# A new order of the ramp and the first chunk in a fused attention and MLP kernel

## The diff under test

- Loads: all keys and queries of the first sequence go ahead of w_in; four v tiles stand between its halves, with a semaphore for each pair; the taps and the next sequence's keys come last.
- The exponentials of step 2 go into the convolution's padded buffer (`prob_third`), and so need not wait for the transposes of step 0.
- The values of step 1 accumulate in dense bank 2, the others in bank 3 as before.
- The transposes of step 3 move from ahead of `up(0)` to behind its first tile, the scores of step 5 from behind it to between its sixth and seventh tile, and its maximum with them.
- Behind step 3 stand 13 down pieces instead of 6 (`SHARES`).
- Tiles 0 to 2 of w_out are split, high and low part, on VectorE ahead of `up(0)`; tiles 3 to 5 within it on ScalarE; two of them get their low part within it.
- The order of the splits of w_in on ScalarE and GpSimd follows. The two zero columns of the first chunk's h tiles are written once.

```diff
+        prob_third = h_pad[:, 0:2, 2:GW + 2].rearrange("p c (i n) -> p c i n", n=P)
...
+        OUT_EARLY = 3
...
-        x_acc = x_ps.rearrange("p (i t) -> p i t", i=PAIRS)
...
-        v_first = sem("v_first")
+        v_first = [sem(f"v_first{i}") for i in range(2)]
...
+        early_hi_out = sem("early_hi_out")
...
+        prob_first = sem("prob_first")
...
+        def x_acc(n):
+            return dense[:, 2 if n == 1 else 3, :].rearrange("p (i t) -> p i t", i=PAIRS)
+        def prob_halves(n):
+            return prob_third if n == 2 else prob[:, n % 2, :, :].rearrange("p (c i) n -> p c i n", c=2)
...
-        SHARES = [[6, 8, 9, 9], [13, 6, 5, 8], [13, 6, 5, 8], [13, 11, 8]]
+        SHARES = [[13, 6, 5, 8], [13, 6, 5, 8], [13, 6, 5, 8], [13, 11, 8]]
...
         def _(sp):
             def load_v(g):
...
-                loaded = v_first if g < V_EARLY else v_loaded[(g - V_EARLY) % 3]
+                loaded = v_first[g // 2] if g < V_EARLY else v_loaded[(g - V_EARLY) % 3]
...
-            load_v(0)
-            load_v(1)
+            load_steps(0, 6, NB, qk_last)
...
-            load_steps(0, 6, NB, qk_last)
+            for g in range(V_EARLY):
+                load_v(g)
+            sp.dma_start(raw_in[:, :, F // 2:F], w_in_t[:, :, F // 2:F]).then_inc(in_loaded[1], 16)
+            load_v(4)
...
-            load_v(2)
-            load_v(3)
-            load_v(4)
-            sp.dma_start(raw_in[:, :, F // 2:F], w_in_t[:, :, F // 2:F]).then_inc(in_loaded[1], 16)
...
-                pe.wait_ge(prob_done, n + 1)
+                if n:
+                    pe.wait_ge(prob_done, n)
+                else:
+                    pe.wait_ge(prob_first, 1)
                 for i in range(HEADS):
-                    last = nc.tensor.transpose(pt_ps[:, i // 4, i % 4 * P:(i % 4 + 1) * P], prob[:, n % 2, i, :],
-                                               ident[:, :])
+                    last = nc.tensor.transpose(pt_ps[:, i // 4, i % 4 * P:(i % 4 + 1) * P],
+                                               prob_halves(n)[:, i // 4, i % 4, :], ident[:, :])
...
             def values(n):
...
-                    pe.wait_ge(v_first, 16 * 2 * (n + 1))
+                    pe.wait_ge(v_first[n], 32)
...
                     for g in (2 * n - V_EARLY, 2 * n + 1 - V_EARLY):
...
-                if later(n):
-                    pe.wait_ge(x_lo, n)
+                if n == 0:
+                    pe.wait_ge(exp_half, 1)
+                elif n == 1:
+                    pe.wait_ge(exp_done, 3)
...
-                    pe.wait_ge(exp_half, 1)
+                    pe.wait_ge(x_lo, 1 if n == 2 else n)
...
                 for u in range(2):
                     for i in range(PAIRS):
                         for h in range(2):
...
-                            last = mm(x_acc[h * HD:(h + 1) * HD, i, u * WINDOW:(u + 1) * WINDOW],
+                            last = mm(x_acc(n)[h * HD:(h + 1) * HD, i, u * WINDOW:(u + 1) * WINDOW],
...
-                    elif f == 0:
-                        pe.wait_ge(exp_done, 3)
+                    if c == 0 and f == 1:
+                        transposes(RAMP)
+                    elif c == 0 and f == FT - 2:
+                        scores(RAMP + 2)
...
-            transposes(3)
             for c in range(NC - 1):
...
                 for n, share in zip(CYCLES[c], SHARES[c]):
-                    if n + 2 < DOUBLES:
+                    if RAMP < n < DOUBLES - 2:
...
         def _(act):
             def exponentials(n):
-                if later(n - 1):
-                    act.wait_ge(trans_done, n - 1)
+                read = {2: 0, 3: 2, 4: 1}.get(n, n - 1)
+                if later(read):
+                    act.wait_ge(trans_done, read)
...
                 for i in [*range(4, HEADS), *range(4)]:
-                    last = nc.scalar.activation(prob[:, n % 2, i, :], score_tile(n, i), ACT.Exp,
+                    last = nc.scalar.activation(prob_halves(n)[:, i // 4, i % 4, :], score_tile(n, i), ACT.Exp,
...
                 for src, dst in x_columns(n):
-                    last = nc.scalar.activation(xt[0][:, :, dst], x_acc[:, :, src], ACT.Copy)
+                    last = nc.scalar.activation(xt[0][:, :, dst], x_acc(n)[:, :, src], ACT.Copy)
...
-                    if c == 0 and 3 <= f < 7:
-                        split_out(f - 3)
+                    if c == 0 and f in (3, 5, 7):
+                        split_out(OUT_EARLY + (f - 3) // 2)
...
+            exponentials(2)
...
-            exponentials(2)
...
+            split_in(2)
...
-            for i in range(2, 6):
-                split_in(i)
+            split_in(3)
...
-            for i in range(6, 8):
+            for i in range(4, 8):
...
                     if n == RAMP:
-                        for t in range(4, FT):
+                        for t in range(FT - 2, FT):
...
                 for src, dst in x_columns(n):
-                    last = vec.tensor_tensor(xt[1][:, :, dst], x_acc[:, :, src], xt[0][:, :, dst].bitcast(F32),
+                    last = vec.tensor_tensor(xt[1][:, :, dst], x_acc(n)[:, :, src], xt[0][:, :, dst].bitcast(F32),
...
             def out_low(t):
-                dve.wait_ge(split_hi_out, t + 1)
+                if t < OUT_EARLY:
+                    dve.wait_ge(early_hi_out, t + 1)
+                else:
+                    dve.wait_ge(split_hi_out, t - OUT_EARLY + 1)
...
+            def out_high(t):
+                dve.wait_ge(out_loaded[0], 16)
+                vec.tensor_scalar(wout[0][:, t, :], raw_out(t), 1.0, None, ALU.mult).then_inc(early_hi_out, 1)
...
             def up(c):
...
                 for f in range(FT + 1):
+                    if c == 0 and f == FT - 1:
+                        softmax_maximum(RAMP + 2)
...
-                    elif c < NC - 1 and CYCLES[c][0] + 2 < DOUBLES:
+                    elif 0 < c < NC - 1 and CYCLES[c][0] + 2 < DOUBLES:
...
                     if f >= 2:
...
-                    if c == 0 and f in (6, 7):
-                        out_low(f - 6)
+                    if c == 0 and f in (5, 7):
+                        out_low(OUT_EARLY + (f - 5) // 2)
...
+            softmax_maximum(2)
...
-                              recip[:, 0, :].unsqueeze(2).to_broadcast([P, HEADS, P]), ALU.mult).then_inc(prob_done, 1)
-            softmax_maximum(2)
+                              recip[:, 0, :].unsqueeze(2).to_broadcast([P, HEADS, P]), ALU.mult
+                              ).then_inc(prob_first, 1)
+            softmax_maximum(3)
...
-            softmax_maximum(3)
...
+            copy_transposed(1)
...
-            copy_transposed(1)
...
+            copy_transposed(2)
...
-            copy_transposed(2)
...
+            for t in range(OUT_EARLY):
+                out_high(t)
+                out_low(t)
...
                     if n == RAMP:
-                        out_low(2)
-                        out_low(3)
+                        out_low(FT - 3)
...
                     if n == RAMP:
-                        for t in range(4, FT):
+                        for t in range(FT - 2, FT):
...
-            pl.memset(carry[:, :, :], 0.0).then_inc(carry_in, 3)
+            pl.memset(carry[:, :, :], 0.0).then_inc(carry_in, FT)
             def normalise(n):
...
-                p = prob[:, n % 2, :, :]
-                pl.tensor_tensor(p, p, recip[:, n % RING, :].unsqueeze(2).to_broadcast([P, HEADS, P]), ALU.mult
+                p = prob_halves(n)
+                r = recip[:, n % RING, :].rearrange("p (c i) -> p c i", c=2)
+                pl.tensor_tensor(p, p, r.unsqueeze(3).to_broadcast([P, 2, HEADS // 2, P]), ALU.mult
...
                 for f in range(FT):
...
-                    if n >= 3:
+                    if c:
...
-                        if c:
-                            pool.wait_ge(carry_out, n - FT + 1)
+                        pool.wait_ge(carry_out, n - FT + 1)
...
-            in_low(0)
...
-            in_low(1)
+            for i in range(4):
+                in_low(i)
...
-            for i in range(2, N_PIECES):
+            for i in range(4, N_PIECES):
...
             for c in range(NC - 1):
```

## The program it belongs to

```python
# q, k, v: (4, 8, 576, 64)
scores = q @ k.T / 8, kept where 0 <= row - col < 64
attn = softmax(scores);  x = (attn @ v) as (4, 576, 512)
h = relu(x @ w_in)                     # w_in 512 x 1024
conv = 3 taps of h along the sequence, per channel, zero padded
x2 = (h * sigmoid(conv)) @ w_out       # w_out 1024 x 512
h2 = relu(x2 @ w_in2)                  # w_in2 512 x 1024
u, g = h2[..., :512], h2[..., 512:];  g = (g - mean) / sqrt(var + 1e-6)
out = (u * (w_spatial @ g + b_spatial)) @ w_out2
```

## The kernel as it stood

| | before |
|---|---|
| time, median of 3 runs | 502.85 us |
| span of the profiled execution | 503.9 us |
| TensorE busy (share of the span) | 480.2 us (95%) |
| VectorE busy | 270.6 us (54%) |
| ScalarE busy | 250.8 us (50%) |
| GpSimd busy | 87.4 us (17%) |
| HBM traffic | 33.03 MB, mean 66 GB/s |
| chain of work that ended last, share of TensorE | 83% |

### Its profile

The page is one execution under the profiler, slowest core; times in us unless marked ns, Lnnn a source line. Parts: engine busy times, 40 slices in busy tenths (PEclk is TensorE's granted clock), DMA queues, the critical chain, the costliest instruction groups (busy, mean ns, idle before and its releaser), DMA issues.

```text
span 503.9 us, 9327 instructions
## 1 busy us (share of the span) xinstructions
PE 480.2 (95%) x3776; PEld 434.6 (86%) x3776; DVE 270.6 (54%) x481; ACT 250.8 (50%) x657; POOL 87.4 (17%) x152
## 2 busy tenths in 40 slices
PE   4699599999999999999999999999999999999997
PEld 3589489888888888888899989989998999989997
DVE  2569975598548956497349644834054503550030
ACT  3679854686439835586058474335213621261212
POOL 2482133041312232142012110000000100010000
PEclk9689989999999999999999999999999999999999
DMA  8941144002330312001500600001000010002002
GB/s 326 392 123 61 43 132 184 1 1 65 126 105 1 105 43 85 1 0 46 186 2 1 202 0 1 0 1 63 32 2 2 27 68 1 0 1 95 1 0 96
DMA packets 13439, 33.03 MB, mean 66 GB/s; under 512 B 1362, under 2 KB 1362, under 8 KB 13396
## 3 DMA queue, kind: packets, MB, share of 16 engines
q1 hardware_dynamic: 13396, 32.43, 18.6%
HBM read 27.71 MB, written 4.72 MB: 64 GB/s over the span
## 4 chain that ended last, share of the span: by engine, by line
PE 83%; ACT 6%; DVE 5%; DMA 2%; issue 1%; POOL 1%; SPq 1%; POOLq 0%; ACTq 0%; DVEq 0%
PE dense L430 44%; PE pt_ps L430 9%; PE score L430 8%; PE pt_ps L641 6%; PE score L641 6%; PE dense L501 4%; PE pt_ps L479 4%; PE score L465 2%; DMA qk<-qk_steps 2%; ACT vp L693 1%; DVE wr L928 1%; POOL ident L1275 1%; PE score L452 1%; DVE negmax L894 1%; DVE qk L1080 1%
## 5 line engine op out<-in xcount | busy, mean ns | idle before, releaser
L430 PE MATMUL dense<-xr,wr 128*128 128x512 f32 (+2 forms) x480 | 101.2, 371 | 0.7 <-DVE xr L913 0.7
L430 PE MATMUL dense<-ar,wr 128*128 128x512 f32 (+2 forms) x456 | 99.6, 374 | 1.3 <-DVE wr L928 1.3
L430 PEld LDWEIGHTS dense<-xr,wr 128*128 128x128 f32 x480 | 87.8, 188 | 13.3 <-DVE xr L913 0.9
L430 PEld LDWEIGHTS dense<-ar,wr 128*128 128x128 f32 x456 | 82.3, 188 | 12.8 <-DVE wr L928 1.9
L951 DVE SCALAR_TENSOR_TENSOR tmp<-tmp,taps 128x512 f32<-128x512 f32 (+2 forms) x80 | 57.0, 713 | 23.8 <-ACT tmp L743 22.3
L1202 POOL TENSOR_TENSOR vp<-vp,recip 128x1024 f32<-128x1024 f32 x17 | 32.6, 1917 | 102.4 <-DVE recip L907 102.4
L693 ACT ACTIVATE vp<-score,bias 128x128 f32<-128x128 f32 x128 | 45.0, 382 | 10.4 <-DVE bias L898 9.1
L430 PE MATMUL dense<-wr,xr 128*128 128x512 f32 x216 | 49.7, 390 | 0.0
L430 PEld LDWEIGHTS dense<-wr,xr 128*128 128x128 f32 x216 | 40.4, 188 | 8.2
L735 ACT ACTIVATE tmp<-dense 128x512 f32<-128x512 f32 (+2 forms) x40 | 22.0, 549 | 33.1 <-PE dense L430 33.1
L1275 POOL TENSOR_TENSOR ident<-ident,minus_half 128x1 f32<-128x1 f32 x18 | 9.9, 548 | 151.6 <-DVE ident L1070 151.6
(11 more groups left out here) (105 smaller groups left out, 705.3 us busy)
## 6 DMA issues: line engine op xcount, KB each, us to landing
vp<-v_rows SPq DMA_DIRECT2D x32, 256.0 KB, 3.7
qk<-qk_steps SPq DMA_DIRECT2D x10, 768.0 KB, 4.5
out_t<-vp SPq DMA_DIRECT2D x16, 288.0 KB, 2.1
x2keep<-w_in SPq DMA_DIRECT2D x2, 1024.0 KB, 9.1
qk<-w_in SPq DMA_DIRECT2D x1, 2048.0 KB, 8.0
qk<-qk_steps SPq DMA_DIRECT2D x3, 512.0 KB, 5.0
x2keep<-w_out SPq DMA_DIRECT2D x1, 1280.0 KB, 13.3
vp<-w_spatial_t SPq DMA_DIRECT2D x1, 1152.0 KB
```

The lines of the kernel that those rows point to most:

```text
L430: last = mm(dst, stationary(a, t), moving(c, t), start=(t == 0 and n == 0), stop=(t == of - 1 and n == 2))
```

## Timing with the edit

New time over old: 0.994, so faster.

The changed kernel took 500.99 us (median of 20 runs, 499.15 to 503.24) against 503.56 us before in the same series (20 runs, 500.48 to 506.78). The ratio is 0.994, with a 95% interval of 0.9919 to 0.9961: it is faster by 0.6%; the medians lie 2.6 us apart, where 9.0 us had been forecast.

What follows compares the result with a forecast made beforehand. The prediction took TensorE to bound the kernel, with its idle time and lower-clock time able to shrink: 502.85 - 3.5 (ramp) - 5.5 (first chunk) = 493.85 us, predicted as 493.9 us, range 489.5 to 499.0 us.

Steps and rivals of the forecast that it cites:

- the ramp: Start of the kernel up to the first up product: starting at 29.5 us instead of 33.05, with clock gain, saves 3.5 us.
- the first chunk: TensorE between 50 and 70 us: idle time of 5.2 us and slow clock of 1.5 us shrink, saving 5.5 of 6.7 us.
- the premise that a gain there reaches the end: Nearly all later TensorE slices are full, so time saved in the ramp and the first chunk reaches the end undiminished.
- half of a possible clock gain: In the ramp, shorter pauses keep TensorE's clock high; half counted within 3.5 us; 2 without the clock, 6 with all.
- The waits for halves of w_out: TensorE's 1.3 us of waits in the first chunk should nearly all go, with three w_out tiles split beforehand.
- The waits for exponentials: First chunk, longest 3.9 us: should nearly all go with scores six inside up and thirteen down pieces behind the fourth values.
- The low clock: First chunk, 0.83 granted between 60 and 70 us behind the long wait: should go too, another 1.5 us.
- about 2 us later: VectorE starts its first-chunk convolution that much later and may hold a product back, so 5.5 of 6.7 us is taken.
- The strongest rival of the prediction: Six early VectorE passes delay the first chunk's convolution; TensorE waits on relu and gated tiles, about 506 us; slower: chance 0.04.

## Looking back

### Why the gain fell short of the prediction

**The measured outcome.** The change made the kernel 0.6% faster (503.56 to 500.99 us, ratio 0.994, 0.9919 to 0.9961; on a second chip 505.12 to 499.36 us, 0.9908). The main cause of the gain is one moved load: with the last keys and queries of the first sequence ahead of v and w_in and nothing else changed, the kernel took 502.11 us against 504.16 us (ratio 0.9955), on a third chip; the whole change was not run there. TensorE no longer stands still for 4.2 us at 10 us, in the profiled execution its clock no longer falls in the ramp, and transposes and values there take about 1.1 us each instead of 2.0. The main cause of the missing gain is VectorE: it set the pace of the first chunk, and the change gave it more to do there.

**The forecast's sum.** It took 3.5 us for the ramp and 5.5 us for the first chunk from 502.85 us. In the pair of traces the ramp gave 5.9 us and the chunk 0.7 us, and the 416 us behind them stayed as they were, so the premise that a gain there reaches the end was right. Between the medians 2.6 us remain of these 6.6 us.

**The ramp.** The prediction said that the first up product would start at 29.5 us instead of 33.05 and give 3.5 us, half of a possible clock gain included (by its own bounds, 2 us without the clock and 6 us with it, half gives 4). The mechanism was right and the place even too modest: it started at 27.16 us. Most of that is the clock. With TensorE's pauses filled with idle transposes, so that the clock stays up, the kernel before started that product at 28.59 us, 4.5 us earlier, and took 501.81 us instead of 505.12 us. That leaves at most 1.4 us of the 5.9 us for the sequence in the ramp, since the filling itself seems to delay this kernel. Against the median, though, the ramp is worth less than its 5.9 us in the trace, because the profiled execution of before was one with a low clock (0.983). Another execution with its span and clock took 505.7 us, 2.9 us more than the median from which the forecast subtracted; others of the same kernel reached 0.997 and 500.5 us. The one moved load, with a first product at 27.23 us, is worth 2.05 us in medians. One step that failed is therefore that the ramp's loss was read from one execution and its gain, 3.5 us, subtracted from a median in which it is worth about 2 us.

**The first chunk.** The prediction took 5.5 of 6.7 us there: 5.2 us of idle time and 1.5 us of low clock. The two traces show 0.7 us between the first product of the first chunk (33.05 and 27.16 us) and that of the second (87.76 and 81.20 us). This is the step that failed most. The waits for halves of w_out, 1.3 us, went as foretold. The waits for exponentials were to go because thirteen down pieces stand behind the fourth values; they fell only from 4.2 to 3.8 us. TensorE had more work ahead of them and waited all the same, since the exponentials came when VectorE let them: with the ramp's pauses filled and TensorE 0.8 us further ahead, the seventh scores, which wait for these exponentials, still started at 59.70 us against 59.51 us. The low clock did not go for good either: in the first trace it stood at the head of the chunk (3.39 us for twelve matmuls), in one from the second chip behind a wait of 3.5 us for the exponentials, and both times the chunk took 54.0 to 54.1 us, so it was not what set the chunk's length. Beside that, the transposes moved into the chunk (1.1 us at the full clock) now stand on its account.

**VectorE's delay.** The prediction named this risk, "about 2 us later", and priced it at 1.2 us of gain lost. The convolution in fact started 8.1 us behind the first product instead of 3.9, 4.1 us later. The six passes that split three tiles of w_out took 6.8 us; at the pace of the last two of them (0.41 + 0.69 us a tile) it would have been 3.3 us. The first two tiles took 2.6 and 3.1 us, while GpSimd was splitting w_in. With these passes left out (TensorE reading another tile in place of the three), the seventh scores started 2.9 us earlier, the second chunk 2.9 us earlier, and the time was 497.23 us against 499.36 us. That they cost as much as they do is shown; that GpSimd is what slows them is read from the traces and was not tried by itself.

**Why the early splits are still no mistake.** With the splits put back where they had stood, and all the rest of the change kept, the exponentials no longer made TensorE wait, and it waited 3.2 us for low parts of w_out instead; the first chunk took 54.5 us against 54.0, and the time was 501.88 us (ratio 0.9958), about that of the one load alone on the same chip (502.11 us). VectorE's work in this chunk can be moved to either side of the exponentials, and TensorE pays on that side. The prediction treated the two waits as two sums to be saved; they are one shortage.

**The strongest rival of the prediction**, that the early passes would cost more than everything saved and give 506 us, was right that the convolution falls behind. But TensorE's wait stood before the seventh scores, for exponentials, and not for relu and gated tiles as it said, and the passes cost 2.1 us in medians and 2.9 us in the traces, less than was saved.

**Left open.** The 2.4 us of waiting that stay without the early splits were not taken apart. The trace points to the maximum of step 5 ahead of the last taps (1.4 us) and to a table load of 1.28 us on ScalarE, and, for the second wait, to two splits of w_out that take 2.94 us together beside GpSimd; none of these was tried. Why two of the four executions without these splits took 2.1 to 2.3 us longer than the other two is not known. Nor is it shown why the gain was 2.6 us in the first series and 5.8 us on the second chip; the share of executions with a high clock differs, 8 of 20 executions of the changed kernel at 0.996 or more in the first, 6 of 10 in the second.

### What to carry to other kernels

Before a wait is put on the account of a change, find the engine that ends it and add up that engine's work up to that point: a wait on exponentials and one on weights can be the same shortage of VectorE, and giving TensorE more to do ahead of it does not make the wait end earlier. Put loads in the order in which TensorE needs them at the start; behind a single pause of 4 us there the clock fell in the trace, and that cost more than the pause: with the clock kept up and the pause left in, the first product already came 4.5 us earlier, and with the pause gone as well 5.8 us. And read the mean clock of several executions before a loss of clock in one trace is counted against a median.

### What the runs showed of the hardware

- **The clock's loss is a matter of the execution.** Behind the same pause of 2.4 us twelve matmuls of the changed kernel took 3.39 us in one profiled execution and 2.37 us in another. The mean clocks of the kernel before ranged from 0.979 to 0.997 in 42 executions, their times from 500.5 to 506.9 us. A group of 32 small matmuls of the ramp took 1.15 us at the upper level of the clock (2.4 GHz) and 1.98 us at the lower one (1.2 GHz). Filling the pauses of the ramp brought the spread of that kernel from 6.3 us to 0.8 us.
- **VectorE's instructions take longer beside GpSimd's, and one seems to have waited out a whole one.** A subtraction of 128x512 took 0.69 us alone and 1.65 us while GpSimd worked, a copy 0.41 and 1.50 us. A multiplication of only 8 elements a row took 1.30 us instead of 0.17: it started at 25.22 us and ended at 26.52 us, when GpSimd's pass of 1.91 us, begun at 24.58 us, had ended at 26.49 us. The Trainium skill's "SBUF — State Buffer", section "Who interferes with whom", says that a VectorE instruction with two inputs in SBUF, or one in a mode that takes two ports, contends with GpSimd for a shared pair of ports, and that in such a mode whoever is second blocks until the other's instruction is through. The subtraction with its two inputs and the end of the multiplication at GpSimd's end agree; that the copy and the multiplication ran in such a mode no row shows. GpSimd pays too: its splits took 1.46 us each beside the early passes (5.82 us for four) and 1.25 us each when these were left out (5.01 us).
